# Seven-product w_out stage of an attention and two-block kernel: one more rounded-u buffer, w_out roundings spread over the tiles, other engine for some u combinations, earlier second W2 load, new order behind the attention tiles

## The edit

- A fourth buffer for rounded u operands, on the place of w_in, which is free after the last tile; `SLOTS` says which operand uses which buffer, and operands 6 and 7 are split in the other order.
- The high parts of w_out operands come one at a time over tiles 4 to 7; DVE takes the low parts of four of them in halves, POOL those of three whole. In POOL's step the gains, sums and low parts stand ahead of the normalisation instead of between or behind it.
- The second half of `project(0)` moves behind the last attention tile, and `project(1)` behind the last tile's `hidden`; its u operand is split earlier. `project(4)` comes ahead of the last `turn_u`.
- For the second group POOL makes T2 and T1 too (DVE before); for the first group DVE makes T4 (POOL before). POOL's weight sums of step 0 now follow all four combinations of the second group.
- The second pair of W2 pieces is loaded after 12 projects instead of after 14; the lists of ACT and DVE behind the tiles are reordered.

```diff
...
+    u_slots += [again(w_in_start + 4 * KD * GROUP, w_in_end, ("u_slot_hi3", [P, KH, HALF], F32R), ("u_slot_lo3", [P, KH, HALF], F32R))]
+    SLOTS = (0, 1, 2, 0, 1, 2, 0, 3, 2, 1, 0, 2, 1, 0)
...
+    SLOT_ORDER = (0, 1, 2, 3, 4, 5, 7, 6, 8, 9, 10, 11, 12, 13)
...
+    WP_HIGH_FIRST, WP_HIGH_SECOND = {5: A12, 6: S1, 7: S2}, {4: A11, 5: A22, 6: S3, 7: S4}
+    WP_LOW, POOL_WP_LOW = {4: A11, 5: A12, 6: A22, 7: S1}, (S3, S2, S4)
...
-                    sp.wait_ge(project_done, 7 * GROUPS)
+                    sp.wait_ge(project_done, 12)
...
+            def mix_second_u(g):
+
+                pool.wait_ge(slot_done, slot_count(7 * g))
+                pool.wait_ge(u_third_mixed[g], 1)
+                b11 = u_block(g, B11)
+                nc.gpsimd.tensor_tensor(b11, u_block(g, T3), b11, ALU.add).then_inc(u_second_mixed, 1)
...
+
+                pool.wait_ge(slot_done, slot_count(7 * g + 3))
+                pool.wait_ge(u_second_mixed, g + 1)
+                b22 = u_block(g, B22)
+                nc.gpsimd.tensor_tensor(b22, b22, u_block(g, T2), ALU.subtract).then_inc(u_first_mixed, 1)
+
...
+            def wp_low(slot):
+
+                pool.wait_ge(wp_hi_done, WP_ORDER.index(slot) + 1)
+                hi, lo = (part[:, wp_at(slot), :].rearrange("p (k n) -> p k n", k=KH) for part in (wp_hi, wp_lo))
+                nc.gpsimd.tensor_tensor(lo, w_block(slot), hi.bitcast(F32), ALU.subtract).then_inc(pool_wp_done, 1)
...
 
-                rstd(i - 2)
-                norm_u(i - 2)
-                normalise(i + 1, 0)
-                normalise(i + 1, 1)
                 if i in (3, 4):
                     for c in range((i - 3) * KH, (i - 2) * KH):
                         apply_gain(c)
-                normalise(i + 1, 2)
-                normalise(i + 1, 3)
-                if i == 4:
+                elif i == 5:
                     sum_wp(S1)
-                elif i == 5:
                     sum_wp(S3)
+                elif i == 6:
                     sum_wp(S2)
-                elif i == 6:
+                elif i == 7:
                     sum_wp(S4)
+                    wp_low(S3)
+                elif i == 8:
+                    wp_low(S2)
+                    wp_low(S4)
                 elif i == 9:
                     mix_third_u(0)
+                rstd(i - 2)
+                norm_u(i - 2)
+                for p in range(PAIRS):
+                    normalise(i + 1, p)
 
             late_distances()
             normalise(0, 0)
             norm_u(T - 2)
             rstd(T - 1)
             norm_u(T - 1)
-            mix_fourth_u(0)
+            mix_third_u(1)
+            mix_second_u(1)
+            mix_first_u(1)
+            mix_fourth_u(1)
             sum_weights(0)
-            mix_third_u(1)
-            mix_fourth_u(1)
...
-            def project(n):
+            def project(n, halves=(0, 1)):
...
-                hi, lo = u_slots[n % RING]
+                if 0 in halves:
...
-                for m in range(2):
+                for m in halves:
...
-                last.then_inc(project_done, 1)
+                if 1 in halves:
+                    last.then_inc(project_done, 1)
...
                 if i == TILES - 1:
-                    project(0)
+                    project(0, (0,))
                 hidden(i - 1, 0)
                 turn_probs(i, 1)
                 hidden(i - 1, 1)
                 last.then_inc(out_done, 1)
 
             T = TILES
-            project(1)
+            project(0, (1,))
             for k in range(KD):
                 hidden(T - 1, k)
+            project(1)
             turn_u(T - 2, 0)
             turn_u(T - 2, 1)
             project(2)
             project(3)
+            project(4)
             turn_u(T - 1, 0)
             turn_u(T - 1, 1)
-            for n in range(4, 12):
+            for n in range(5, 12):
...
+                elif n == 7:
+                    act.wait_ge(hidden_done, TILES)
                 else:
-                    act.wait_ge(project_done, n - 2)
+                    act.wait_ge(project_done, max(m for m in range(n) if SLOTS[m] == SLOTS[n]) + 1)
...
                 copy_probs_t(i, 0)
+                if i in WP_HIGH_FIRST:
+                    wp_high(WP_HIGH_FIRST[i])
                 square(i - 2)
                 exps(i + 1, 0)
                 exps(i + 1, 1)
+                if i == TILES - 1:
+                    slot_high(1)
                 copy_probs_t(i, 2)
                 exps(i + 1, 2)
                 exps(i + 1, 3)
-                if i == 4:
-                    wp_high(A11)
-                    wp_high(A12)
-                elif i == 5:
-                    wp_high(A22)
-                    wp_high(S1)
-                elif i == 6:
-                    wp_high(S3)
-                    wp_high(S2)
-                elif i == 7:
-                    wp_high(S4)
+                if i in WP_HIGH_SECOND:
+                    wp_high(WP_HIGH_SECOND[i])
                 elif i == TILES - 2:
                     slot_high(0)
-                elif i == TILES - 1:
-                    slot_high(1)
                 hidden_exp(i - 1)
...
             T = TILES
+            slot_high(2)
             keep_project(0, "part")
-            slot_high(2)
             square(T - 2)
             slot_high(3)
+            hidden_exp(T - 1)
             keep_project(0, "seventh")
+            copy_u(T - 2)
             slot_high(4)
-            copy_u(T - 2)
-            hidden_exp(T - 1)
             square(T - 1)
+            slot_high(5)
+            slot_high(7)
             load_silu()
-            slot_high(5)
+            slot_high(6)
             copy_u(T - 1)
-            slot_high(6)
-            slot_high(7)
+            slot_high(8)
             x_set_high(0, T3)
-            slot_high(8)
             slot_high(9)
             x_set_high(0, B11)
+            slot_high(10)
             keep_project(1, "part")
-            slot_high(10)
...
             wa_raw_high(0)
             slot_high(13)
+            wa_sums_high(0)
             x_set_high(0, T2)
-            wa_sums_high(0)
             x_set_high(0, T1)
...
-            def wp_low(slot):
+            def wp_low(slot, half):
 
                 dve.wait_ge(wp_hi_done, WP_ORDER.index(slot) + 1)
                 hi, lo = (part[:, wp_at(slot), :].rearrange("p (k n) -> p k n", k=KH) for part in (wp_hi, wp_lo))
-                nc.vector.tensor_tensor(lo, w_block(slot), hi.bitcast(F32), ALU.subtract).then_inc(wp_done, 1)
+                ks = slice(half * KH // 2, (half + 1) * KH // 2)
+                last = nc.vector.tensor_tensor(lo[:, ks, :], w_block(slot)[:, ks, :], hi[:, ks, :].bitcast(F32), ALU.subtract)
+                if half == 1:
+                    last.then_inc(wp_done, 1)
...
+            def mix_fourth_u(g):
+
+                dve.wait_ge(u_second_mixed, g + 1)
+                dve.wait_ge(slot_done, slot_count(7 * g + 4))
+                b21 = u_block(g, B21)
+                nc.vector.tensor_tensor(b21, b21, u_block(g, T2), ALU.subtract).then_inc(u_fourth_mixed, 1)
...
                 mask(i + 1, 3)
                 reciprocals(i + 1, 0)
-                if i == 5:
-                    wp_low(A11)
-                    wp_low(A12)
-                elif i == 6:
-                    wp_low(A22)
-                    wp_low(S1)
-                elif i == 7:
-                    wp_low(S3)
-                    wp_low(S2)
-                elif i == 8:
-                    wp_low(S4)
+                if i == TILES - 1:
+                    slot_low(1)
+                if i - 1 in WP_LOW:
+                    wp_low(WP_LOW[i - 1], 1)
                 copy_probs_t(i, 3)
                 reciprocals(i + 1, 1)
                 hidden_max(i - 1)
-                if i == TILES - 2:
+                if i in WP_LOW:
+                    wp_low(WP_LOW[i], 0)
+                elif i == TILES - 2:
                     slot_low(0)
...
             hidden_mean(T - 2)
-            slot_low(1)
             slot_low(2)
             slot_low(3)
-            mix_project(0, "sum")
             mix_first_u(0)
             hidden_max(T - 1)
-            slot_low(4)
             hidden_solu(T - 1)
             hidden_mean(T - 1)
+            mix_project(0, "sum")
+            slot_low(4)
+            mix_fourth_u(0)
             mix_project(0, "u3")
             slot_low(5)
             mix_project(0, "third")
+            slot_low(7)
             slot_low(6)
             mix_project(0, 11)
-            slot_low(7)
-            mix_second_u(1)
+            slot_low(8)
             mix_project(0, 22)
-            slot_low(8)
-            mix_project(0, 21)
             x_set_low(0, T3)
             slot_low(9)
             x_set_low(0, B11)
+            mix_project(0, 21)
             slot_low(10)
-            mix_first_u(1)
+            mix_x(0, T2)
             mix_project(1, "sum")
             x_set_low(0, B22)
-            mix_x(0, T2)
             slot_low(11)
```

(83 more changed lines are left out.)

## What the kernel has to compute

```python
# attention: batch 2, 8 heads, 768 tokens, head_dim 64; 8 global and 96 local keys
scores = q @ k.T / 8 + alibi_bias                   # masked to global or local keys
x = softmax(scores) @ v                             # 1536 tokens x 512
# block 1: w_in 512 x 1024, w_out 1024 x 512
h = x @ w_in
solu = h * softmax(h)
x1 = (layernorm(solu) * g_ln) @ w_out
# block 2: w_in 512 x 2048, w_out 2048 x 512
h2 = x1 @ w_in2
out = (h2 * sigmoid(h2)) @ w_out2                   # 1536 x 512
```

## The kernel as it stood

| | before |
|---|---|
| time, median of 3 runs (lowest to highest) | 507.86 us (507.66 to 508.53) |
| the profiled execution: time, span | 507.11 us, 505.3 us |
| PE busy | 475.6 us (94%) |
| DVE busy | 319.2 us (63%) |
| ACT busy | 274.5 us (54%) |
| POOL busy | 211.4 us (42%) |
| granted PE clock, mean | 0.98 |

### One profiled run, no edit

How to read it: one execution, slowest core, us unless ns; L and a number is a source line. 1 busy time by engine, 2 the same in 40 slices (tenths; PEclk the granted TensorE clock), 3 DMA queues, 4 the chain that set the end, 5 groups by cost and what they waited for, 6 DMA issues and landing times.

```text
span 505.3 us, 7903 instructions
## 1 busy us (share of the span) xinstructions
PE 475.6 (94%) x2758; PEld 417.2 (83%) x2758; DVE 319.2 (63%) x706; ACT 274.5 (54%) x575; POOL 211.4 (42%) x294
## 2 busy tenths in 40 slices
PE   8999989999998899897679999999999999999997
PEld 6678868788886898896569998898989989899896
DVE  6887657877665667897166756666546565454632
ACT  4987778877784453453155535554354544445422
POOL 6435679865751349032142244422443423443200
PEclk9999999999999799898979999999999999999999
DMA  8894413333100020000420222102215022220003
GB/s 248 246 290 124 116 53 99 91 98 98 38 3 0 1 83 2 0 1 0 166 75 10 84 84 84 56 29 83 84 62 212 21 82 84 84 83 1 0 2 125
DMA packets 14937, 39.20 MB, mean 78 GB/s; under 512 B 1872, under 2 KB 1872, under 8 KB 14896
## 3 DMA queue, kind: packets, MB, share of 16 engines
q1 hardware_dynamic: 14736, 38.31, 23.9%
q10 hardware_dynamic: 160, 0.37, 0.3%
HBM read 35.53 MB, written 3.15 MB: 77 GB/s over the span
## 4 chain that ended last, share of the span: by engine, by line
PE 78%; DVE 8%; POOL 4%; ACT 4%; issue 3%; DMA 2%; SPq 0%; DVEq 0%; ACTq 0%; POOLq 0%
PE hidden_ps L1103 23%; PE hidden_ps L946 12%; PE even_ps L1126 9%; PE side_ps L1126 9%; PE odd_ps L1126 9%; PE odd_ps L929 4%; PE odd_ps L983 3%; PE odd_ps L899 3%; PE even_ps L888 2%; PE even_ps L983 2%; DVE u_slot_lo L1580 2%; PE side_ps L888 2%; PE side_ps L958 2%; ACT probs L1200 1%; POOL u_f L778 1%
## 5 line engine op out<-in xcount | busy, mean ns | idle before, releaser
L848 POOL TENSOR_TENSOR wo_lo<-w_raw,wo_hi 128x512 fp32r<-128x512 f32 x32 | 40.9, 1300 | 154.0 <-ACT wo_hi L1383 154.0
L1395 ACT ACTIVATE act_hi<-mix_c 128x384 fp32r<-128x384 f32 x64 | 33.6, 525 | 96.8 <-DVE mix_c L1762 96.6
L676 POOL TENSOR_SCALAR probs<-probs,exp_inv 128x232 f32<-128x232 f32 x88 | 46.9, 551 | 22.5 <-DVE exp_inv L1555 20.1
L1200 ACT ACTIVATE probs<-logits,low_logit 128x232 f32<-128x232 f32 x96 | 45.7, 478 | 5.8 <-DVE low_logit L1542 3.2
L1767 DVE TENSOR_TENSOR act_lo<-mix_c,act_hi 128x384 fp32r<-128x384 f32 x64 | 36.4, 572 | 16.4 <-ACT mix_c L1396 15.6
L1762 DVE TENSOR_TENSOR mix_u<-hidden_ps,mix_p 128x384 f32<-128x384 f32 x16 | 8.9, 558 | 54.7 <-PE hidden_ps L1103 54.4
L946 PE MATMUL hidden_ps<-w_in_hi,x_hi 128*128 128x512 f32 x96 | 41.5, 433 | 0.0
L946 PE MATMUL hidden_ps<-w_in_hi,x_lo 128*128 128x512 f32 x96 | 37.9, 395 | 0.0
L946 PE MATMUL hidden_ps<-w_in_lo,x_hi 128*128 128x512 f32 x96 | 37.6, 392 | 0.0
L1396 ACT ACTIVATE mix_c<-mix_c 128x384 f32<-128x384 f32 x64 | 32.5, 508 | 0.0
L1580 DVE TENSOR_TENSOR u_slot_lo<-u_f,u_slot_hi 128x1536 fp32r<-128x1536 f32 x14 | 28.4, 2042 | 5.3 <-ACT u_slot_hi L1264 5.3
(11 more groups left out here) (219 smaller groups left out, 1469.3 us busy)
## 6 DMA issues: line engine op xcount, KB each, us to landing
w_raw<-w SPq DMA_DIRECT2D x16, 1024.0 KB, 4.9
v_sb<-v_win SPq DMA_DIRECT2D x12, 448.0 KB
k_raw<-k_t SPq DMA_DIRECT2D x23, 232.0 KB, 3.7
out<-out_sb SPq DMA_DIRECT2D x12, 256.0 KB, 2.0
q_raw<-q_t SPq DMA_DIRECT2D x23, 128.0 KB, 3.5
w_in_raw<-w_in SPq DMA_DIRECT2D x4, 512.0 KB, 8.4
w_out_f<-w_out SPq DMA_DIRECT2D x4, 512.0 KB, 7.5
k_raw<-k_t ACTq DMA_DIRECT2D x1, 232.0 KB, 3.4
```

The source lines that it names most:

```text
L676: last = nc.gpsimd.tensor_scalar(probs[p][:, e, :], probs[p][:, e, :], exp_inv[:, p, e:e + 1], 0.0, ALU.mult, ALU.add)
L848: nc.gpsimd.tensor_tensor(wo_lo[j % 2][:, c, :], w2_raw[j % 2][:, c, BANK:2 * BANK], wo_hi[j % 2][:, c, :].bitcast(F32), ALU.subtract).the ...
L1200: last = nc.scalar.activation(probs[p][:, e, :], logits[b][:, e, :], ACT.Exp, scale=-1.0, bias=low_logit[:, b, e:e + 1], accum_out=exp_sum ...
L1395: nc.scalar.activation(act_hi[c][:, :], mix_c[c][:, :], ACT.Silu)
```

## Timing with the edit

The kernel now needs 4.7% less time.

| | before | after |
|---|---|---|
| time, median (lowest to highest), 4 runs each | 508.19 us (507.66 to 508.66) | 484.30 us (483.09 to 484.93) |
| the profiled execution: time, span | 507.11, 505.3 us | 484.71, 482.9 us |
| PE busy | 475.6 us (94%) | 469.6 us (97%) |
| granted PE clock, mean | 0.98 | 0.993 |

The ratio is 0.9527 (95% interval 0.9504 to 0.9551): 23.9 us less by the medians, where 13 were forecast.

The account below looks back on a forecast made before the run. PE was taken to bound the kernel almost everywhere, except between the last attention tile and the second block's second step, where it waits for operands. 7 + 3.5 + 2 + 1.5 - 1 = 13 us, so 494.8 us, range 488.5 to 500.5 us.

Parts of the forecast that it names:

- the term for the attention tiles: Tiles 5 to 8: more GpSimd work ahead of the normalisation, taken as even with what spreading gives back on DVE and ACT.
- the W2 load: Before the second block's second step: releasing the load two projects earlier removes nearly all of an 8.6 us wait, 7 us.
- The wait of 4.2 us before project 1: Before project 1: splitting its u operand earlier and moving other PE work into the gap wins 3.5 us.
- the slow clock behind it: Granted clock of 0.88 over 25 us after the first wait, 3 us of slow clock: 1.5 us back.
- The term for GpSimd's T3 of the second group: Before the second group's products: T3 now comes ahead of the weight sums, winning 2 us of a 2.8 us wait.
- The cost set against it: Before the first sum product: a longer GpSimd chain may leave PE waiting, estimated at 1 us lost.
- The forecast of what might go wrong: GpSimd, near full, delays normalised probabilities in four tiles and the weight sums, 16 us, ending about 517 us; slower: chance 0.04.

## Review

### Why the prediction was wrong

The direction and the largest cause were right; the size was not. The forecast was 13 us less, 494.8 us, and the measurement was 24 us less, 484.3 us. The main cause is the second pair of W2 pieces, loaded after 12 projects instead of 14: with this edit alone the kernel before took 498.0 us in place of 508.5, and the changed kernel with the load put back took 493.2 us in place of 484.3, so it is worth 8.9 to 10.5 us. By stages of the profiled executions, the forecast and what the traces show compare so:

| stage | forecast, us | shown, us |
|---|---|---|
| attention tiles | 0 | 4.4 |
| projects 0 and 1 and the last tile's hidden | 3.5 + 1.5 | 6.5 |
| projects 2 to 13 | 2 - 1 | 1.0 + 0.6 |
| late W2 load | 7 | 9.9 |
| sum | 13 | 22.4 |

- The step that failed outright is the term for the attention tiles. The prediction set more GpSimd work against what the spread roundings give back on DVE and ACT, and wrote "I take that as even"; the traces show 4.4 us of lead when the projects begin. With the gains put first on GpSimd alone the kernel took 504.9 us, 3.6 us less: ACT had stood 2.37 us waiting for these gains in front of a rounding, and PE 2.38 us behind ACT. The waits of PE showed this in the kernel before (`PE side_ps L888 <- ACT u_f L1230: 3.1, 2, 2.4`: 3.1 us in two waits, the longest 2.4), a row that the sum left out. The prediction looked at GpSimd's load (26.64 of 30 us busy) instead of at the order of its list: what mattered was not how much it did but that the gains stood behind normalisations. In the changed kernel it is nearly as full in this stretch (25.80 us), and PE is at 30.00 of 30 us. Of the 4.4 us, 2.6 arise at this wait, 1.0 around the second (0.7 us at 98 us), and 0.4 stand already at 43 us, where no edit acts yet: they are scatter and no work of the change.
- For the W2 load the mechanism was named rightly (the wait nominally for mix_u is one for the load), but the term, 7 us, was mis-sized. It took 1.6 us off the wait of 8.6 us without saying what would keep them. Nothing did: with the load early 0.14 us of the wait was left. The load came not some 8 us earlier, as the prediction has it from the two projects alone, but about 18 (issued at 227.9 in place of 245.6 us), since products and waits of PE lie between those projects. And the prediction counted no slow clock behind this wait, although the stretch from 250 to 260 us had it at 0.66: 12 matmuls took 4.2 us there and 2.7 us with the load early.
- The wait of 4.2 us before project 1 and the slow clock behind it were put at 3.5 + 1.5 = 5 us. The stage gave 6.5: both went wholly (the project behind it took 6.7 us and now takes 4.2). But this gain doesn't stand by itself. With the edits around the last tile alone the kernel took 505.3 us, only 3.2 us less, since PE then waited 2.8 us for the last tile's u; with project 4 moved ahead of that wait it took 503.8 us, since a wait of 3.7 us appeared before project 5, where DVE's low part took 4.74 us beside GpSimd's T4. The changed kernel has neither wait. It has T4 on DVE, other lists and a fourth buffer there, and which of them removes the second one was not tried.
- The term for GpSimd's T3 of the second group, 2 us of a wait of 2.8, was too high. Those 2.8 us were two waits, and the one before the second group's products was 2.5. T3 starts 14 us earlier, yet this wait is still 2.2 us: T3 now waits for the last tile's copy of u, and the DVE operation behind it takes 3.66 us beside GpSimd's next combination. The cost set against it, 1 us for the longer GpSimd chain before the first sum product, did not come: that wait is 3.1 us where it was 3.2, now ended by another operand. That the two terms net came near what was measured, 1 us against 1.6, is luck: both were wrong.
- The forecast of what might go wrong (GpSimd, near full, delays the tiles) did not happen: in the changed kernel PE is busy throughout the 115 us from 50 to 165 us.

Four small moves of order (the load early, the gains first, the edits around the last tile, project 4 ahead of the last turn_u), with no other division of work, took the kernel to 490.3 us, three quarters of the gain. The last 6 us come with the spread roundings, the new lists and division and the fourth buffer, which were not separated.

### What to carry to other kernels

When the engine that bounds the kernel waits for an operation whose inputs were ready, look at what stands ahead of that operation on its own engine's list: here one load held up two lists, and releasing a 4.75 us transfer earlier gave 10 us. Count a wait whole when all of its chain hangs on one release, and read the granted clock behind it, which here added 1.5 us to 8.5. Sum every wait row of the bounding engine before judging how full the helpers are, and expect a lead won at one place to be given back at the next wait, unless that too is moved.

### What the runs showed of the hardware

A DVE operation with two inputs in SBUF doesn't merely slow down beside a GpSimd one; in the cases here it ends 1.6 us after it. With the edits around the last tile and project 4 ahead of the last turn_u, DVE's low part (128x1536) started at 184.04 us, GpSimd's T4 ended at 187.16, and DVE's operation ended at 188.78, 1.6 us later; alone the same operation takes 1.75 us. In the changed kernel one started at 187.44, GpSimd's ended at 189.49 and it ended at 191.10, again 1.6 us later (a line of DVE's timeline and one of GpSimd's):

```profile
187.44 3.66 DVE L1621 TENSOR_TENSOR u_slot_lo<-u_f,u_slot_hi 128x1536 fp32r<-128x1536 f32 x1 [5.23 <-ACT u_slot_hi L1309]
...
185.97 3.52 POOL L800 TENSOR_TENSOR u_f<-u_f 128x1536 f32<-128x1536 f32 x1
```

The Trainium skill, "SBUF — State Buffer", section "Who interferes with whom", says that a DVE instruction with two SBUF inputs contends with a GpSimd instruction that reads SBUF, and that the one which comes second waits for the whole of the other; these two cases agree, with 4.74 and 3.66 us for an operation of 1.75. It holds for GpSimd too. In the kernel before, its T3 of the second group started at 196.04 us, a DVE low part that was under way ended at 197.70, and T3 ended at 201.06, 3.36 us later: 5.02 us in all, where it takes 3.49 us in a gap of DVE's operations in the changed kernel. So in these traces moving a combination from one of these engines to the other pays only where the other doesn't run such an operation at that moment.

What a short wait costs in clock differed between like places. In the changed kernel the wait of 2.2 us before project 7 was followed by 6.0 us for its 24 matmuls; in the same kernel with the load put back, the same wait of 2.2 us was followed by 4.4 us. The wait of 2.4 us at 71 us was followed by a granted clock of 1.00 in the kernel before and of 0.75 and 0.68 in the same kernel with the load early. So such a term is worth from nothing to some 1.6 us, in one execution and another.
